# Attention, an MLP and a routed MLP in one kernel: an expert's tile numbers read one expert sooner, query turned one place sooner, the last group's scatter behind its stored rows

**Profile.** The page is one execution under the profiler, slowest core; times in us unless marked ns, Lnnn a source line. Parts: engine busy times, 40 slices in busy tenths (PEclk is TensorE's granted clock), DMA queues, the critical chain, the costliest instruction groups (busy, mean ns, idle before and its releaser), DMA issues. The chain is left out here.

```text
span 1379.2 us, 21188 instructions
## 1 busy us (share of the span) xinstructions
PE 1342.3 (97%) x6823; PEld 1100.6 (80%) x6823; DVE 838.6 (61%) x1797; ACT 550.6 (40%) x1097; POOL 500.0 (36%) x589
## 2 busy tenths in 40 slices
PE   5999999999999999999999999998999999999997
PEld 5887888888888888878887887876788888888886
DVE  3476574574574674674675756555666666666665
ACT  3443334233333233333333333333455545445543
POOL 2642232232132232232132225404555555555551
PEclk9999999999999999999999999998999999999999
DMA  8644656666666567557565564878995113851270
GB/s 231 185 109 152 201 118 198 191 134 195 190 139 206 162 145 215 159 142 214 154 155 154 150 147 155 223 238 226 326 335 211 48 49 115 301 209 48 71 265 21
DMA packets 224809, 237.50 MB, mean 172 GB/s; under 512 B 100142, under 2 KB 143054, under 8 KB 224722
## 3 DMA queue, kind: packets, MB, share of 16 engines
q1 hardware_dynamic: 173042, 210.67, 51.2%
q0 software_dynamic: 9472, 19.96, 4.4%
q10 hardware_dynamic: 42208, 5.79, 2.6%
HBM read 148.07 MB, written 89.30 MB: 172 GB/s over the span
## 5 line engine op out<-in xcount | busy, mean ns | idle before, releaser
L690 POOL TENSOR_TENSOR stage<-stage,stage_hi 128x512 f32<-128x512 f32 x128 | 171.3, 1338 | 540.1 <-ACT stage_hi L1159 538.7
L1509 DVE TENSOR_TENSOR g_sb<-g_sb 128x512 f32<-128x512 f32 x144 | 102.4, 711 | 294.7 <-ACT g_hi L1216 291.7
L1214 ACT ACTIVATE g_sb<-ps_h 128x512 f32<-128x512 f32 x144 | 86.1, 598 | 455.3 <-DVE g_lo L1513 229.1
L835 PE MATMUL ps_h<-xT_hi,weights 128*128 128x512 f32 (+1 forms) x580 | 230.3, 397 | 0.0
L835 PE MATMUL ps_y<-g_hi,weights 128*128 128x512 f32 x576 | 228.1, 396 | 0.0
L837 PE MATMUL ps_h<-xT_hi,weights 128*128 128x512 f32 (+1 forms) x580 | 225.5, 389 | 0.0
L836 PE MATMUL ps_h<-xT_lo,weights 128*128 128x512 f32 (+1 forms) x580 | 225.2, 388 | 0.0
L837 PE MATMUL ps_y<-g_hi,weights 128*128 128x512 f32 x576 | 224.5, 390 | 0.0
L836 PE MATMUL ps_y<-g_lo,weights 128*128 128x512 f32 x576 | 224.3, 389 | 0.0
L1244 ACT ACTIVATE kv_sb<-ps_h 32x256 f32<-32x256 f32 x384 | 143.8, 374 | 121.4 <-PE ps_h L1011 110.7
L1011 PE MATMUL ps_y<-weights,xT_hi 128*128 128x512 f32 x656 | 176.8, 391 | 0.7 <-DVE xT_lo L1690 0.7
(11 more groups left out here) (265 smaller groups left out, 1726.3 us busy)
## 6 DMA issues: line engine op xcount, KB each, us to landing
stage<-in_moe_w SPq DMA_DIRECT2D x128, 256.0 KB
w_hi<-stage_hi SPq DMA_DIRECT2D x128, 256.0 KB
w_lo<-stage SPq DMA_DIRECT2D x128, 256.0 KB
weights<-w_hi SPq DMA_DIRECT2D x32, 1024.0 KB, 5.5
weights<-w_lo SPq DMA_DIRECT2D x32, 1024.0 KB
rows<-y_sb SPq DMA_DIRECT2D x36, 256.0 KB
k_sb<-in_k SPq DMA_DIRECT2D x28, 160.0 KB, 3.4
v_sb<-in_v SPq DMA_DIRECT2D x28, 160.0 KB, 3.3
```

The lines of the kernel that those rows point to most:

```text
L690: pool.tensor_tensor(stage[n % 2][:, :], stage[n % 2][:, :], stage_hi[n % 2][:, :].bitcast(F32), ALU.subtract).then_inc(split_lo, 1)
L835: pe.matmul(out_ap, lhs[0], rhs[0], start=start, stop=False)
L1214: act.activation(g_sb[:, :], ps_h[c % 2][:, 0:GROUP], ACT.Relu).then_inc(h_read, 1)
L1509: dve.tensor_tensor(g_sb[:, :], g_sb[:, :], g_sb[:, :], ALU.mult).then_inc(g_done, 1)
```

**Old kernel.**

- median of 3 runs: 1378.05 us
- profiled execution, its own time: 1380.95 us
- span of the profiled execution: 1379.2 us
- mean granted TensorE clock: 0.993
- TensorE busy (PE): 1342.3 us (97%)
- VectorE busy (DVE): 838.6 us (61%)
- ScalarE busy (ACT): 550.6 us (40%)
- GpSimd busy (POOL): 500.0 us (36%)
- moved by DMA: 237.50 MB, mean 172 GB/s

**Task.**

```python
# attention without softmax: 8 batches, 8 heads, 576 rows, 64 columns
kv  = einsum('bhsd,bhse->bhde', k, v)
out = einsum('bhsd,bhde->bhse', q, kv)
out = out / sqrt(mean(out * out, -1) + 1e-6) * g_norm
x   = out.transpose(0, 2, 1, 3).reshape(4608, 512)
# MLP, 512 -> 2048 -> 512
x   = relu(x @ w_in) ** 2 @ w_out
# routed MLP: each token goes to one of 8 experts, 512 -> 1024 -> 512
logits = x @ w_gate + modality_bias[modality_id]
e_idx  = argmax(logits, 1)
gate_w = softmax(logits)[arange(N), e_idx]
for e in range(8):
    mask = e_idx == e
    out[mask] = gate_w[mask, None] * (relu(x[mask] @ w1[e]) @ w2[e])
```

**Patch.** Six things change. On each engine that loops over the experts the bounds of expert e + 1 are loaded to registers after the first tile of expert e, not at the start of expert e + 1. The turns of q for the tiles 1 to 3 of a group move from the places 16, 20 and 24 to 15, 19 and 23; within VectorE's chunk that puts the turns 1 and 2 ahead of the scaling of rows with which they share a chunk. The scatter of the last group's token numbers waits until the last group's rows are stored; before, only what came after it waited. The first four pieces of expert 1 are loaded within the last group, and the pieces of expert 0 sooner in it; before, expert 1's were loaded around the last store of rows. Three small VectorE operations at the end of the last group's routing are left out, and one that makes `sent_past` is moved ahead, to the end of the last group. The count of tokens reads the last column of `before` directly.

```diff
     ATTEND = [(5, "kv", 0), (5, "kv", 1), (10, "kv", 2), (10, "kv", 3),
               (8, "qT", 0), (14, "heads", 0), (17, "xT", 0),
-              (16, "qT", 1), (18, "heads", 1), (21, "xT", 1),
-              (20, "qT", 2), (22, "heads", 2), (25, "xT", 2),
-              (24, "qT", 3), (26, "heads", 3), (29, "xT", 3)]
+              (15, "qT", 1), (18, "heads", 1), (21, "xT", 1),
+              (19, "qT", 2), (22, "heads", 2), (25, "xT", 2),
+              (23, "qT", 3), (26, "heads", 3), (29, "xT", 3)]
...
+            counted = {e: (tiles_of(eng, e), tile_before(eng, e)) for e in range(2)}
             for e in range(E):
-                n_tiles, previous = tiles_of(eng, e), tile_before(eng, e)
+                n_tiles, previous = counted[e]
                 if e == 0:
                     at_start()
                 if e:
                     at_tile(previous, e, 0)
+                    if e + 1 < E:
+                        counted[e + 1] = tiles_of(eng, e + 1), tile_before(eng, e + 1)
                 with eng.Fori(1 if e else 0, n_tiles) as t:
...
-                        for piece in FIRST_WEIGHTS_AT.get(c, ()):
-                            sp.wait_ge(h_ps, m.count(CH, 2 * piece + 2))
-                            load_weights(0, 0, piece)
+                        for e, piece in FIRST_WEIGHTS_AT.get(c, ()):
+                            sp.wait_ge(h_ps, m.count(CH, 2 * piece + (2 if e == 0 else 5)))
+                            load_weights(e, e, piece)
...
-            FIRST_WEIGHTS_AT = {8: (0,), 9: (1,), 10: (2,), 11: (3,), 12: (4,), 13: (5,), 15: (6, 7)}
+            FIRST_WEIGHTS_AT = {5: [(0, 0)], 6: [(0, 1)], 7: [(0, 2)], 8: [(0, 3)], 9: [(1, 0)], 10: [(0, 4)], 11: [(1, 1)],
+                                12: [(0, 5), (1, 2)], 13: [(1, 3)], 14: [(0, 6)], 15: [(0, 7)]}
...
             sp.wait_ge(y_ps, GROUPS)
-            load_w1(1, range(2))
             for T in range(EARLY):
                 sp.wait_ge(early_row_in[T], 64)
             store_rows(Group(GROUPS - 1))
-            load_w1(1, range(2, 4))
...
+            pool.wait_ge(rows_out, 64 * GROUPS)
             send_ids(Group(GROUPS - 1))
 
             def first_ids():
-                pool.wait_ge(rows_out, 64 * GROUPS)
                 pool.wait_ge(next_set, 1)
...
                 elif place == "hidden":
                     pe.wait_ge(entries_done, GROUPS)
-                    pe.matmul(ps_b[0:1, 0:E], ones[:, 0:1], before[:, 0, :], start=True, stop=True).then_inc(counts_ps, 1)
+                    pe.matmul(ps_b[0:1, 0:E], ones[:, 0:1], before[:, TILES, :], start=True, stop=True).then_inc(counts_ps, 1)
...
             pe.wait_ge(tiles_done, 1)
+            counted = {e: (tiles_of(pe, e), tile_before(pe, e)) for e in range(2)}
             for e in range(E):
-                n_tiles, previous = tiles_of(pe, e), tile_before(pe, e)
+                n_tiles, previous = counted[e]
                 if e:
                     for piece in range(4):
                         pe.wait_ge(weights_in[e % 2][piece], filled(e))
                     hidden_of(previous + 1, e % 2)
                     output_of(previous, (e - 1) % 2)
+                    if e + 1 < E:
+                        counted[e + 1] = tiles_of(pe, e + 1), tile_before(pe, e + 1)
...
                 elif what == "last bias":
                     routing("bias", Group(GROUPS - 1))
+                    dve.wait_ge(ids_sent, GROUPS)
+                    dve.tensor_copy(sent[:, :], token[:, :]).then_inc(sent_made, 1)
+                    dve.wait_ge(sent_made, 1)
+                    dve.tensor_scalar(sent_past, sent[:, :], -4.0 * N, None, ALU.add).then_inc(slots_done, 1)
...
                     dve.wait_ge(ids_sent, r.count(1, 1))
+                    if r.c == GROUPS - 1:
+                        dve.tensor_copy(entry_i[:, :], pick[:, 6, :]).then_inc(entries_done, 1)
+                        return
                     then(dve.tensor_copy(entry_i[:, :], pick[:, 6, :]))
...
                 for t in range(TILES):
                     dve.tensor_scalar(slot_of[t], slots, pick[:, 6, t:t + 1], None, ALU.is_equal).then_inc(slots_done, 1)
-                dve.tensor_scalar(sent_past, sent[:, :], -4.0 * N, None, ALU.add).then_inc(slots_done, 1)
```

More of the change, by code:

```diff
@@ L344, in routed_mlp_program @@
             sem(x) for x in ("strips_ps", "strips_done", "gate_spread", "y_turns", "wg_in", "route_made"))
-        spread_ps, tables_made = sem("spread_ps"), sem("tables_made")
+        spread_ps, tables_made, sent_made = sem("spread_ps"), sem("tables_made"), sem("sent_made")
         passed = sem("passed")
@@ L596, in _, with load_w1 @@
             all_groups(group)
[L598 to L603, removed]
+            def load_w1(e):
+                sp.wait_ge(h_ps, tile_before(sp, e - 1) * 2 + (GROUPS * CH + 2))
+                sp.sem_inc(passed, 1)
+                for piece in range(4):
                     at_once = 2
@@ L606, in load_w1 @@
                         sp.wait_ge(weights_in[e % 2][piece - at_once], filled(e))
-                    elif e > 1:
+                    else:
                         sp.wait_ge(weights_in[(e - 1) % 2][piece + 6], filled(e - 1))
@@ L611, in load_w2 @@
             def load_w2(e):
-                if e > 1:
-                    sp.wait_ge(y_ps, tile_before(sp, e - 1) + (GROUPS + 1))
-                    sp.sem_inc(passed, 1)
+                sp.wait_ge(y_ps, tile_before(sp, e - 1) + (GROUPS + 1))
+                sp.sem_inc(passed, 1)
                 for piece in range(4, 8):
@@ L633, in _ @@
             sp.wait_ge(lists_in, 16)
-            load_w2(1)
+            for piece in range(4, 8):
+                sp.wait_ge(weights_in[1][piece - 2], filled(1))
+                load_weights(1, 1, piece)
             sp.wait_ge(tiles_done, 1)
@@ L1606, in then @@
                     instruction.then_inc(route_step, 1)
-                    dve.wait_ge(route_step, GROUPS * ROUTE_STEPS + step)
+                    dve.wait_ge(route_step, GROUPS * ROUTE_STEPS - 3 + step)
                 dve.wait_ge(counts_ps, 1)
```

**Estimate beforehand.** TensorE was taken to bound the kernel, busy 1342.3 of 1379.2 us. The terms -0.5 (registers), -3 (turned q), -0.7 (numbers of slots), +1 (hand-over) and -1 (ScalarE) sum to -4.2 us: 1373.9 us, range 1369 to 1379 us.

**After the run.** About level: a run takes 0.46% less time than it did.

The changed kernel takes 1373.26 us (median of 18 runs, 1369.18 to 1376.67); before, measured beside it, took 1378.77 us (18 runs, 1376.42 to 1386.31). The ratio is 0.9954, 95% interval 0.9942 to 0.9966: 0.46% faster. The profiled execution has a span of 1373.8 us (1375.77 us by its own time), 5.4 us less than that of before.

A forecast was written before the change was run, and what follows sets the result against it.

The forecast's parts named there:

- the turns of q: In the groups: turning q for tile 2 ahead of a row scaling frees most of TensorE's 3.5 us of waits, -3 us.
- the hand-over: Groups to experts: last rows' store some 4 us sooner, four scatters (5.2 us) behind it, later lists; about +1 us.
- the registers: In the expert loop: registers loaded sooner are worth about 0.5 us over seven boundaries between experts.
- ScalarE's waits: TensorE's 2.7 us of waiting for ScalarE may shrink a little, with less to move there; counted as -1 us.
- The wait for the numbers of slots: TensorE's 1.4 us wait after the last group's routing: VectorE loses four small operations there, about -0.7 us.
- The lists: At the hand-over: they come back about 2 us later than before, and TensorE's place for them may then wait.
- The stand of 4.7 us before tile 3: At the hand-over: TensorE waits 4.7 us, as tile 3's gather can't begin until the last rows are seen stored at 942.13 us.
- The strongest way to the other side: At the hand-over: store no sooner, 5.2 us of scatters in full, late lists add 2 us, gains of 4 us eaten: 1381 us.

**Why the prediction was right, and which of its steps were not.**

The forecast was 1373.9 us, by a sum of -4.2 us; measured were 1373.26 us, and by the ratio of 0.9954 6.3 us less than before. Time and direction came out right, the hand-over between the parts did not. That the sum lies 0.6 us from the median measured is partly luck: the turns of q and the hand-over gave more than it had, the registers and ScalarE's waits less.

**The main cause is the order of two VectorE instructions in each group.** In the kernel before, VectorE scaled a row block first and then turned q for tile 2, and in seven groups TensorE stood up to 0.6 us before the products that take the turned q (the heads of that tile). With the turn put first, those waits are gone. With this alone on the kernel before, the ratio was 0.9970 (0.9956 to 0.9983), 4.1 us less; with everything else of the change but this, it was 0.9989 (0.9977 to 1.0001). The profiles agree: TensorE's first product behind the groups began at 909.43 to 913.62 us in the six kernels with the turn first, and at 916.36 and 916.96 us in the two without. The prediction had this at -3 us, read from the row of waits (3.5 us in six pieces): the mechanism was right and the size somewhat low, since the seventh piece stood in the profile as "issue", 0.6 us, and was left out. It also didn't see that the scaling ahead of the turn took 1.79 us, where the same operation took 0.65 us without GpSimd's subtraction beside it.

**The wait for the numbers of slots**, at TensorE's first product that needs them from the last group's routing, was forecast 0.7 us shorter, through the four small operations that leave VectorE's path. It fell from 1.4 to 0.5 us. It was not tried alone; with the old form of these operations, but the turns of q and the new order of the scatter, the kernel still waited 1.3 us there and reached 0.9956, so its share of the time is too small to see.

**The hand-over from the groups to the experts was forecast at +1 us, and this step failed.** It took the store of the last rows to be held back by rival traffic, 2 MB of weights and the scatters, and gave it 4 us once they were gone; the scatters behind it, 5.2 us, were to cost more than that. The store in fact is seen landed about 7 us sooner, 6.8 us after its issue against 14.5 before, and the weights have no part in it: with the weights back at their old time it still took 6.8 us, with the scatter alone back at its old place 13.3 us. In that last kernel the DMA engines had moved the store's bytes by 931 us and then moved 1 GB/s for 7 us until the store and the scatter completed together. So there the store waited not for bandwidth but for a completion that came with the scatter's. With the weights around the store, as in the kernel before, the DMA engines were busy in that time (share 1.01, 113 GB/s), and that the same thing holds the store there is argued from the order alone: moving only the scatter behind the store brought it from 13.7 to 6.9 us there as well. So the gather of tile 3 starts 13.8 us after the store's issue instead of 16.8, though 5 us of scatters now lie between; of these 3 us the order alone gives about 1 us (14.7 against 15.6 us, 13.8 against 15.2 us), the rest is the other parts and the difference between executions. The lists did come back later, 18.6 us after the store's issue instead of 17.7 (941.05 less 922.47; 945.32 less 927.61), less than the 2 us forecast. That TensorE may then wait for them, as the prediction said, did not happen in the profile of the changed kernel, but it did in three of its variants: 2.8 us with the weights at their old time, 0.8 us with the turns of q put back, 0.7 us with the registers put back.

What this gives in time is likely about 2 us: the changed kernel has 0.9954 and 0.9974 with the scatter back at its old place, and the turns of q have 0.9970 alone and 0.9956 together with the new order. Both pairs point the same way by 0.14 to 0.20%; the intervals of each pair overlap, so the size is not settled. Over all kernels with the turns of q moved, the four with the scatter behind have 0.9942 to 0.9957 and the two with it at once 0.9970 and 0.9974. Part of this may lie in the clock: the mean granted clock of the runs was 0.9950 in the changed kernel and 0.9936 with the scatter at its old place, by an estimate 1.9 us less below full clock (span times what the clock lacks to 1), and 0.9938 against 0.9933 in the other pair. Why it differs was not tried.

**The stand of 4.7 us before tile 3**, which the prediction treated as a fixed part of the kernel, is not fixed. With only the turns of q moved, the hand-over being that of before, TensorE did not stand there for the gathered rows at all. The profiled execution of before was only 2.2 us above its median, so the stand can't be put down to that one execution altogether either; one profile of each kernel doesn't tell how often it occurs. In the profile of the changed kernel it stood later instead, 4.1 us before tile 5. In order of time: VectorE turns the gathered rows of tile 5, for which it had waited 5.5 us; then ScalarE moves hidden values out of ps_h; then TensorE goes on:

```profile
972.11 0.45 DVE L1396 STREAM_TRANSPOSE k_sb<-k_sb 128x256 f32<-128x256 f32 x1 [5.45 <-DMA k_sb<-rows,v_sb]
...
975.24 0.77 ACT L1249 ACTIVATE kv_sb<-ps_h 32x256 f32<-32x256 f32 x2 [1.88 <-DVE kv_sb L1543]
...
976.17 2.05 PE L1013 MATMUL ps_h<-weights,xT_hi 128*128 128x512 f32 x4 [4.08 <-ACT kv_sb L1249]
```

This stand cost more than itself. In the 4.3 us behind it the granted clock was 0.50 (the 1.2 GHz level) and four matmuls took 2.05 us, against 1.07 us later at a clock of 1.00 (the 2.4 GHz level). The first row is the stretch before the gathered rows were there:

```profile
966.00:972.00 6.00, 6.00 (x27) 4.69 (x25) 0.45 (x1) 2.99 (x8) 3.42 (x7) 1.00 0.95 325
976.20:980.50 4.30, 4.30 (x10) 3.41 (x11) 3.36 (x6) 1.15 (x2) 1.55 (x3) 0.50 1.02 370
984.00:988.00 4.00, 4.00 (x20) 3.30 (x19) 2.56 (x6) 3.56 (x9) 2.69 (x4) 1.00 1.00 344
```

In the kernel before the first four matmuls behind its 4.7 us took 2.04 us too. The clock also fell at the hand-over, in the changed kernel to a mean of 0.51 from 926.8 to 933.7 us, where TensorE had stood for no longer than 0.54 us just before and had run products of one column. The gathers run while the next weights are loaded (DMA share 0.95 before the rows were there), and the tile that stands differs between the profiles. That the weights make the gathered rows late is argued from the traces and was not tried.

**The gain of 1 us on TensorE's waits for ScalarE failed too**: they grew from 2.7 to 5.2 us in the profile, 4.1 us of them the stand just shown.

**The registers loaded sooner** were forecast at -0.5 us. Put back, the kernel took 1370.14 us, ratio 0.9942 (0.9927 to 0.9957), not slower than the changed one. No gain of theirs can be seen; in the stretch of the expert loop from 1000 to 1050 us TensorE was busy 49.96 of 50 us already before. Why the median is even lower stays open.

**The strongest way to the other side**, that the store lands no sooner and the scatters add their 5 us in full, did not occur: the store was seen landed about 7 us sooner, which outweighs the 5 us of scatters behind it.

**What to carry to other kernels.**

When the busiest engine stands for a fraction of a microsecond in every round, look at what the engine it waits for did just before: here a swap of two VectorE instructions that share a slot, at no cost, was worth 0.3%. Look also at what GpSimd does beside it: the instruction in front took 1.79 us there and 0.65 us elsewhere. When a store has something waiting on it, try the scatter of small elements behind that wait: here it brought the store's landing 7 us forward and likely gave 0.14 to 0.20% of the time. Look at the DMA share between the last bytes and the waiter: where it was near zero, as in the kernel with the weights out of the way, it was the completion that was late, not the traffic; with other traffic around, only the changed order told. A stand near a change of phase, seen in one profile, should be seen in a second execution before it is put into a sum.

**What was not expected of the hardware.**

- A scatter of 4 x 128 numbers of 4 bytes was seen complete only about 7 us after the end of its last issue: 7.0 us in the changed kernel (941.05 less 934.08), with only the first gathers moved in between, and 7.5 us with the scatter at its old place and the weights sooner (938.39 less 930.93), with 1 GB/s moved.
- A store of 1 MB in pieces of 512 bytes, issued 0.9 to 1.6 us before such a scatter on another queue, was seen landed 13.3 to 14.5 us after its issue in three kernels, and 6.6 to 6.9 us after it in the five in which the scatter came behind. In one of the three it was seen landed 0.4 us ahead of the scatter, in the other two 3.2 and 5.8 us ahead.
- 2 MB of weights issued right behind that store on its own queue did not delay it: 6.8 and 6.9 us with them, 6.6 to 6.9 us without.
- A VectorE multiplication of 128x512 numbers took 1.79 us while a GpSimd operation of 1.29 us ran beside it, and 0.65 us without one; a VectorE transpose of the same size took 0.70 to 0.71 us beside it, as elsewhere.
